# Early weight pieces of an attention and mixture-of-experts kernel subtracted in other units of the attention

**Trace summary.** How to read it: one execution, slowest core, us unless ns; L and a number is a source line. 1 busy time by engine, 2 the same in 40 slices (tenths; PEclk the granted TensorE clock), 3 DMA queues, 4 the chain that set the end, 5 groups by cost and what they waited for, 6 DMA issues and landing times.

```text
span 808.0 us, 14901 instructions
## 1 busy us (share of the span) xinstructions
PE 769.8 (95%) x5065; PEld 676.9 (84%) x5066; DVE 331.1 (41%) x595; ACT 252.6 (31%) x551; POOL 247.5 (31%) x199
## 2 busy tenths in 40 slices
PE   5978888987999999999999999999999999999998
PEld 4877777876999999999999999888888888888886
DVE  7899999664222222222222224332313323133131
ACT  4655564613222222222223222231212312123120
POOL 3365585514325357535265403200101002000000
PEclk9999999998999999999999999999999999999999
DMA  6877887368738478757487412110100101000001
GB/s 237 314 255 261 281 291 236 111 215 297 237 118 272 141 279 288 241 191 242 158 268 225 140 46 61 44 38 26 41 30 19 42 26 39 30 9 13 26 1 40
DMA packets 43894, 117.67 MB, mean 146 GB/s; under 512 B 5200, under 2 KB 14160, under 8 KB 43856
## 3 DMA queue, kind: packets, MB, share of 16 engines
q1 hardware_dynamic: 19680, 57.97, 21.8%
q0 software_dynamic: 13664, 39.33, 14.2%
q10 hardware_dynamic: 10512, 19.86, 7.1%
HBM read 70.15 MB, written 17.10 MB: 108 GB/s over the span
## 4 chain that ended last, share of the span: by engine, by line
PE 82%; DVE 6%; issue 4%; DMA 4%; ACT 1%; SPq 1%; POOL 0%; ACTq 0%; DVEq 0%; POOLq 0%
PE bank L512 58%; PE last_two L512 11%; PE bank L569 3%; PE bank L420 2%; PE bank L465 2%; DVE behind L867 1%; PE bank L434 1%; PE bank L442 1%; PE bank L543 1%; DVE before L878 1%; DMA al_t<-in_alpha 1%; DMA xn<-sorted_x 1%; PE bank L617 1%; DMA qk_t<-in_qk 1%; PE bank L425 1%
## 5 line engine op out<-in xcount | busy, mean ns | idle before, releaser
L512 PE MATMUL bank<-xdt,wt 128*128 128x512 f32 x648 | 151.5, 390 | 0.0
L512 PEld LDWEIGHTS bank<-xdt,wt 128*128 128x128 f32 x648 | 121.2, 188 | 25.1
L512 PE MATMUL bank<-wt,xt_r 128*128 (+1 forms) x558 | 137.9, 401 | 1.1 <-DVE xt_r L1019 1.1
L512 PE MATMUL bank<-wt,ht_r 128*128 x744 | 136.8, 338 | 0.0
L512 PEld LDWEIGHTS bank<-wt,ht_r 128*128 128x128 f32 x744 | 128.0, 188 | 0.1
L332 POOL TENSOR_TENSOR wt<-stage,wt 128x1536 fp32r<-128x1536 f32 x32 | 112.1, 3504 | 48.7 <-DMA wt<-stage 48.4
L512 PEld LDWEIGHTS bank<-wt,xt_r 128*128 128x128 f32 x558 | 104.5, 192 | 22.2 <-issue 1.3
L954 DVE TENSOR_TENSOR ht_r<-bank,ht_r 128x512 fp32r<-128x512 f32 x62 | 39.9, 686 | 127.4 <-ACT ht_r L722 127.4
L404 POOL DMA_INDIRECT xd<-sorted_y,slot x24 | 24.7, 1030 | 198.2 <-issue 97.4
L512 PE MATMUL bank<-c_r,wp 128*128 128x512 f32 x288 | 66.9, 391 | 0.0
L833 ACT CAST c_r<-c_sb 128x512 fp32r<-128x512 f32 x48 | 29.8, 621 | 111.6 <-DVE c_sb L1094 111.6
(11 more groups left out here) (120 smaller groups left out, 966.0 us busy)
## 6 DMA issues: line engine op xcount, KB each, us to landing
wt<-stage POOLq DMA_DIRECT2D x36, 768.0 KB, 5.5
stage<-in_stream SPq DMA_DIRECT2D x32, 768.0 KB, 5.2
qk_t<-in_qk SPq DMA_DIRECT2D x24, 512.0 KB
al_t<-in_alpha SPq DMA_DIRECT2D x24, 258.5 KB, 4.4
v_nat<-in_v SPq DMA_DIRECT2D x24, 256.0 KB, 4.0
sorted_y<-yn ACTq DMA_DIRECT2D x31, 192.0 KB, 2.1
xn<-sorted_x ACTq DMA_DIRECT2D x30, 192.0 KB, 2.4
stage<-in_stream ACTq DMA_DIRECT2D x6, 768.0 KB, 4.9
```

What stands on the lines that cost most here:

```text
L512: last = t.matmul(dst, lhsT=left(l, c), rhs=right(r, c), start=c == 0 and (l, r) == (HI, HI), stop=c == blocks - 1 and l == LO)
```

**Timings so far.**

| what | value |
|---|---|
| time, median of 3 (lowest to highest) | 809.33 us (805.73 to 813.04) |
| profiled execution, time and span | 809.83 us and 808.0 us |
| PE busy | 769.8 us (95%) |
| DVE busy | 331.1 us (41%) |
| ACT busy | 252.6 us (31%) |
| POOL busy | 247.5 us (31%) |

**Task.**

```python
for t in range(S):      # attention with decay: B=4, H=8, S=768, D=48
    state = alpha[:, :, t, :, None] * state + einsum('bhd,bhe->bhde', k[:, :, t], v[:, :, t])
    y[:, :, t] = einsum('bhd,bhde->bhe', q[:, :, t], state)
x = y as (3072, 384)
e_idx = argmax(x @ w_gate)                       # 8 experts
for e in range(E):      # the rows of each expert; F = 1024
    out[mask] = gate_w * eom * (maximum(x[mask] @ w1[e], 0) @ w2[e])
a, b = x @ w1, x @ w2                            # second network, on all rows
return ((a * b) @ w3) @ w_out
```

**Change tried.** Thirds of pieces 0 to 5 were subtracted one in each unit from 5 to 22. Now pieces 0 and 1 take units 2 to 7, pieces 2 and 3 the units 9, 11, 13, 15, 17 and 19, and pieces 4 and 5 are subtracted after the 24 units, behind the issues of the last scatters. The loads go out in units 0, 1, 5, 8, 14 and 17 (before 1, 4, 7, 10, 13 and 16), the writes of the high parts in 0, 3, 7, 12, 20 and 22 (before 3, 6, 9, 12, 15 and 18).

```diff
@@ POOL, step(i) @@
+                for n, steps in enumerate(third_steps):
+                    for t in range(3):
+                        if steps[t] == i:
+                            third_of_piece(n, t)
                 for n in range(FIRST):
-                    if 0 <= i - third_step[n] < 3:
-                        third_of_piece(n, i - third_step[n])
-                for n in range(FIRST):
-                    if third_step[n] - 2 == i:
+                    if round_step[n] == i:
                         round_piece(n)
...
-            third_step = [5 + 3 * n for n in range(FIRST)]
+            third_steps = [(2, 3, 4), (5, 6, 7), (9, 11, 13), (15, 17, 19)]
+            round_step = [0, 3, 7, 12, 20, 22]
...
+            for n in range(len(third_steps), FIRST):
+                for t in range(3):
+                    third_of_piece(n, t)
             pool.wait_ge(scattered, 16 * U)
@@ ACT @@
+            piece_step = [0, 1, 5, 8, 14, 17]
...
-                if i % 3 == 1 and i // 3 < FIRST:
-                    early_piece(i // 3)
+                for n in range(FIRST):
+                    if piece_step[n] == i:
+                        early_piece(n)
```

**Estimate beforehand.** The prediction took DVE to bound the attention and PE the expert loop. Its terms, -6 + 1 + 1 + 1 = -3 us, took 809.3 to 806.3 us, with 801 to 811.5 us holding it 8 times in 10.

**Effect.** The kernel now needs 1.0% less time.

| | before | with the change |
|---|---|---|
| time, median of 10 (lowest to highest) | 809.24 us (804.72 to 813.90) | 800.79 us (797.39 to 802.57) |
| ratio, 95% interval | | 0.9898 (0.9871 to 0.9924) |
| profiled execution, time and span | 809.83 and 808.0 us | 799.77 and 798.0 us |
| DVE busy | 331.1 us | 327.6 us |
| POOL busy | 247.5 us | 249.3 us |

A forecast was written before the change was run, and what follows sets the result against it.

The forecast's parts named there:

- That POOL's thirds block DVE's scalings: Attention: scalings of q or k take 2.01 us beside a mask and a third, 0.69 us alone; about 16 us lost.
- DVE sets the pace of the attention: Attention: DVE is busy in nine tenths of most slices up to about 150 us, and every unit waits for it.
- The gain of the attention: Nine late units lose their thirds: 0.7 us won in each, about 6 us, as the mask stays.
- The start: First units: three added thirds cost 1 us; loads of pieces 0 and 1 in a row cost some 1 us more.
- Attention in all: The 24 units: -6 us gain, +1 us for added thirds, +1 us for the loads in a row.
- Past the attention: Behind the scatters: six thirds, some 7.7 us, hold up DVE's small steps; mostly hidden by the transfer chain, cost 1 us.
- The forecast that the expert loop does not change: Expert loop, behind the attention: bound by PE, so no change in its time.
- The sum: Whole kernel: -6 + 1 + 1 + 1 = -3 us, from 809.3 to 806.3 us.
- The strong way to a slower kernel: First tile's product 7.7 us late, crowded early transfers undo the gain: about 817 us; slower by over 1% has chance 0.06.

**Why the kernel became faster, and what the prediction had wrong.**

In short: POOL subtracts a third of a weight piece in each of 18 of the 24 units of the attention; the change moves six of these thirds behind the attention and spreads the others, and the kernel went from 809.24 to 800.79 us. The main cause is that the thirds read SBUF while DVE scales q and k, which takes two inputs from SBUF. DVE's scaling then waits until POOL's instruction has ended: undisturbed it takes 0.69 us, and the nine longest before, 1.37 to 2.72 us, each ended 0.54 to 0.57 us after a third had ended. With the 18 thirds replaced in place by zero fills of almost the same length, which read nothing, the two scalings fell from 49.2 to 35.2 us over the attention and the kernel from 807.53 us (the runs of before beside it) to 795.83 us. With the change the scalings fell to 39.0 us. In the second half of the attention, from unit 11 to unit 23, the kernel was 9.0 us faster in the profiled executions, and 8.1 us of that is the scalings' own time. With the six thirds moved behind the attention and nothing else changed, the kernel took 804.16 us, 5.7 us less than before. The Trainium skill, SBUF — State Buffer, section "Who interferes with whom", says that a VectorE instruction with two SBUF inputs contends with a GpSimd instruction that reads SBUF and not with one that only writes it. The traces agree on both: the same scaling took 2.01 us beside the end of a mask and a third, and 0.69 us beside two fills.

Point by point:

- **That POOL's thirds block DVE's scalings, and that DVE sets the pace of the attention.** Right, as just said.
- **The gain of the attention: 0.7 us in each of nine units, about 6 us, because the mask stays and the third is only about two thirds of the loss.** This is the first step that failed: the mechanism was right, and the gain was sized too small. In the very row that the prediction read, the mask ended at 107.71 us, 0.2 us after the scaling had started, so it explains some 0.2 of the 1.3 us lost. With the thirds gone and the masks kept, the scalings lost 35.2 - 33.1 = 2 us of the 16 us that they lost before, so the thirds were almost nine tenths of it. A mask alone mostly lies beside the scan, which loses nothing (1.23 us), and has ended, or nearly, when the scaling starts; the third right behind it is what reaches the scaling. The two scalings together fell by 10.2 us over the attention, where the forecast has 5 us (6 won, 1 lost in the units that gained a third). From unit 11 to unit 23 the change took seven thirds out and 9.0 us off, 1.3 us each; a line through the seven profiled kernels with reading thirds gives 1.15 us each.
- **The start: 1 us for three added thirds and 1 us for the two loads in a row.** Not settled. Unit 11 began at 70.83 us instead of 68.40 us, which is about the 2 us of the forecast, but one and the same start varies: with only the six late thirds moved further back, unit 11 began at 74.82 us. DVE waited 7.0 us for alpha's transfers, before 3.8 us. With the loads and writes early and all thirds as before, it waited 3.8 us, and the kernel took 807.80 us, which can't be told from before (0.9982 with an interval of 0.9961 to 1.0004). With the start put back as before, the changed kernel took 801.48 us, but with two more thirds in the second half.
- **Attention in all: -4 us.** It was -6.5 us at the last scatter: the scalings gave 10.2 us, and waits took some of it back.
- **Past the attention: +1 us, because six thirds in a row hold DVE.** This term had the wrong sign. The blocking came, 6.55 us for two subtractions that take 1.29 us, but it cost nothing on the chain: the second tile waits for the pads and its rows. The stretch from the last scatter to the first second-matrix product of the expert loop was 3.6 us shorter in the profiled execution, not longer. Of that 2.7 us are one product of 18 matmuls, 7.04 us in the kernel of before and 4.38 us in the changed one. Ahead of its tile PE had stood idle for 3.07 us and for 0.72 us, and in the kernel of before the granted clock was 0.50 where the product began. The late thirds didn't bring this: with the six moved behind the routing the kernel took 802.01 us and the stretch 30.0 us, and with fills in place of all thirds, where nothing comes late, it took 30.0 us as well, against 34.1 us before and 30.4 us with the change. With the transfers early and all thirds as before it was 31.5 us. The forecast that the expert loop does not change was right: 607.7 us before and 607.9 us after.
- **The sum.** -3 us was forecast, to 806.3 us, and -8.4 us measured: 800.79 us is just under the low end of 801 us. In the profiled pair, 10.0 us apart, the attention accounts for 2.5 us of the 7.0 us missed and the stretch past it for 4.6 us, most of that the one slow product of before; how often that product is slow is not shown. The strong way to a slower kernel, with DVE blocked through the whole run of thirds at a cost of 7.7 us, met just the blocking and not the cost.

What the clock of PE adds is the part that stays open. The mean granted clock of whole executions was 0.983 to 0.992 in the 20 of before that ran beside the experiments and 0.993 to 0.999 in the ten of the change. Among executions of one and the same kernel 0.01 less went with about 5 us more (3.4 to 7.9 us, by kernel), so the difference of 0.010 in the means would be about 5 of the 8.4 us if it were a cause. But a lower clock can also be a sign of the same waits, and not their cause. Between 60 and 140 us PE was busy for 67.5 us at a mean clock of 0.94 before and for 72.7 us at 1.00 after, with DVE as the slower engine. From unit 11 to unit 23, DVE's own busy time fell by 8.3 of the 9.0 us, which leaves 0.7 us to all of its waits, those for PE among them. What a lower clock costs by itself, beyond the 2.7 us of that one product, was not tried. The Trainium skill, TensorE: Matmul & The Clock Gate, section "Part 1: The HAM clock gate", says that the clock follows how busy PE has been and that the point at which it rises varies from run to run. No kernel here has two traces, so that variation is not shown by itself; over the eight kernels the 18 equal matmuls took 4.36 to 7.04 us, in no clear order with the idle time ahead of them (7.04 us behind 3.07 us of idle time, 5.96 us behind 0.94 us, 4.36 us behind 1.97 us).

**What to carry to other kernels.**

Work that is hidden on POOL isn't hidden if it reads SBUF while DVE runs two-input instructions: look for one instruction of DVE that has two lengths (0.69 and 2.0 us here), and see what POOL does beside the long one. Count how many such instructions POOL runs in the part that DVE bounds, and move them to where another engine or a transfer sets the pace; which unit they stand in mattered less here than how many there were (with six of them in even instead of odd units the kernel took 801.81 us instead of 800.79 us). To price it, keep the other engine's time and take only its reading away, as the fills did.

**What the runs showed of the hardware that I had not expected.**

A two-input DVE instruction is held through several POOL instructions in a row, not through one. In the timeline of the changed kernel, past the attention, two subtractions of DVE that take 1.29 us alone lie beside six thirds:

```profile
160.13 6.55 DVE L970 TENSOR_TENSOR ht_r<-w3n,ht_r 128x512 fp32r<-128x512 f32 x2
```

```profile
160.68 3.77 POOL L319 TENSOR_TENSOR wt<-stage,wt 128x512 fp32r<-128x512 f32 x3
164.62 4.58 POOL L319 TENSOR_TENSOR wt<-stage,wt 128x512 fp32r<-128x512 f32 x3 [0.17 <-POOL wt L319]
```

The first of the two took 4.88 us and ended at 165.01 us, after the first three thirds, though it had started 0.55 us before them; why it lost that race is open. The gap of 0.17 us behind them, where POOL waits for its own semaphores, may have let it in. The second took 1.75 us, and POOL's last three took 1.52, 1.73 and 1.40 us instead of 1.28 us, so POOL is held up as well. Scans with one input in SBUF and one in PSUM ran at 1.23 us beside either.
